# A bank table for transposed probabilities, and another order of SyncE's transfers, in an attention and two-MLP kernel

## The edit

The bank of a transposed tile comes from a table of ten entries, and `tiles_since` finds the last user of the bank in that table. SyncE's order in a head becomes: running sums of the head two on, queries and keys of the head three on, values of the next head, store of the head before.

```diff
+BANK = (0, 1, 2, 0, 1, 2, 1, 0, 1, 2)
...
         def pt_bank(p, i):
 
-            return (up[0], up[1], ps_pt[:])[(QT * p + i) % 3]
+            return (up[0], up[1], ps_pt[:])[BANK[QT * p + i]]
 
         def tiles_since(p, i):
 
             n = QT * p + i
-            return 3 if n >= 3 else n + 2 * QT - next(x for x in range(2 * QT - 1, -1, -1) if x % 3 == n % 3)
+            return next(k for k in range(1, 2 * QT + 1) if BANK[n - k] == BANK[n])
...
             def head_alone(m, p, first=False):
                 u = 2 * m + p
+                if exists(u + 2):
+                    load_sums(u + 2, p)
+                if exists(u + 3):
+                    load_qk(u + 3, 1 - p)
                 if exists(u + 1):
                     load_v(u + 1)
-                if exists(u + 3):
-                    load_qk(u + 3, 1 - p)
-                if exists(u + 2):
-                    load_sums(u + 2, p)
                 if not first:
                     store_head(*before(m, p))
```

## What the kernel has to compute

```python
def _attn_ref(q, k, v, s):              # q, k, v: 4 x 8 x 576 x 64, s: 4 x 8 x 576
    scores = (1 / np.sqrt(D)) * np.matmul(q, k.transpose(0, 1, 3, 2))
    cum = np.cumsum(np.maximum(s, 0.0), axis=-1)
    bias = -(cum[:, :, :, None] - cum[:, :, None, :])
    scores = np.where(causal, -1e9, scores + np.minimum(bias, 0.0))
    attn = softmax(scores)              # exp(scores - max) / (sum + 1e-9)
    return np.matmul(attn, v)

def _moe_ref(x, g_ln, w_ch1, w_ch2):    # x: 4 x 576 x 512
    xn = (x - mu) / np.sqrt(var + 1e-6) * g_ln
    return x + np.maximum(xn @ w_ch1, 0.0) @ w_ch2

def _moe2_ref(x, U, V, w_ch1, w_ch2):
    u = x + (x.transpose(0, 2, 1) @ U @ V).transpose(0, 2, 1)
    return u + np.maximum(u @ w_ch1, 0.0) @ w_ch2
```

## The kernel as it stood

| | |
|---|---|
| time, median of 3 | 1116.61 us |
| the profiled execution's time | 1116.53 us |
| its span | 1114.8 us |
| TensorE busy over the span | 1061.1 us (95%) |
| stretch 30 to 350 us (attention) | TensorE busy 284.12 of 320.00 us, granted clock 0.89 |
| same stretch, other engines | VectorE 194.74, ScalarE 186.97, GpSimd 193.20 us |
| stretch 350 to 1115 us (MLPs) | TensorE busy 757.91 of 765.00 us, granted clock 1.00 |

### Its profile

How to read it: one execution, slowest core, us unless ns; L and a number is a source line. 1 busy time by engine, 2 the same in 40 slices (tenths; PEclk the granted TensorE clock), 3 DMA queues, 4 the chain that set the end, 5 groups by cost and what they waited for, 6 DMA issues and landing times.

```text
span 1114.8 us, 19776 instructions
## 1 busy us (share of the span) xinstructions
PE 1061.1 (95%) x6776; PEld 922.8 (83%) x6776; DVE 733.5 (66%) x1513; ACT 497.3 (45%) x977; POOL 450.1 (40%) x473
## 2 busy tenths in 40 slices
PE   6889889898897999999999999999999999999998
PEld 4667667676787898889888889888988888888887
DVE  5565666557558768867867857976865856766532
ACT  4566666566444344444444434543423432433321
POOL 7677676677116423333424232333232423332100
PEclk9889898889898999999999999999999999999999
DMA  7654454545241321322231343432142233223141
GB/s 227 209 156 127 127 153 132 139 127 168 80 142 57 114 77 57 114 76 76 76 114 57 104 161 101 160 108 87 57 138 97 69 98 115 82 87 114 57 126 45
DMA packets 117861, 122.90 MB, mean 110 GB/s; under 512 B 44001, under 2 KB 84961, under 8 KB 117793
## 3 DMA queue, kind: packets, MB, share of 16 engines
q1 hardware_dynamic: 117792, 121.99, 35.2%
HBM read 103.01 MB, written 18.95 MB: 109 GB/s over the span
## 4 chain that ended last, share of the span: by engine, by line
PE 87%; DVE 3%; issue 3%; DMA 3%; SPq 1%; ACT 1%; POOL 1%; DVEq 0%; POOLq 0%; ACTq 0%
PE ps_up L707 10%; PE ps_up L708 9%; PE ps_up L709 9%; PE ps_acc L754 6%; PE ps_acc L753 6%; PE ps_acc L755 6%; PE ps_s L754 5%; PE ps_s L753 5%; PE ps_s L755 5%; PE ps_s L612 3%; DMA cum_b<-cum_dram 3%; PE ps_up L623 3%; PE ps_x L644 2%; PE ps_x L645 2%; PE ps_x L646 2%
## 5 line engine op out<-in xcount | busy, mean ns | idle before, releaser
L707 PE MATMUL ps_up<-z,w 128*128 128x256 f32 x896 | 255.8, 285 | 4.8 <-DVE z L1160 3.8
L709 PE MATMUL ps_up<-z,w 128*128 128x256 f32 x896 | 254.5, 284 | 0.0
L708 PE MATMUL ps_up<-z,w 128*128 128x256 f32 x896 | 254.5, 284 | 0.0
L547 POOL TENSOR_TENSOR w_f<-raw 128x256 f32<-128x256 f32 x64 | 69.0, 1079 | 409.0 <-DMA raw<-in_moe_w_ch 401.2
L707 PEld LDWEIGHTS ps_up<-z,w 128*128 128x128 f32 x896 | 172.3, 192 | 11.0 <-DVE z L1160 4.2
L708 PEld LDWEIGHTS ps_up<-z,w 128*128 128x128 f32 x896 | 172.5, 193 | 5.0
L709 PEld LDWEIGHTS ps_up<-z,w 128*128 128x128 f32 x896 | 172.8, 193 | 0.0
L753 PE MATMUL ps_acc<-w_hi,h 128*128 128x512 f32 x320 | 126.9, 397 | 1.9 <-DVE x_res L1186 1.9
L754 PE MATMUL ps_acc<-w_lo,h 128*128 128x512 f32 x320 | 126.8, 396 | 0.0
L755 PE MATMUL ps_acc<-w_hi,h 128*128 128x512 f32 x320 | 126.2, 394 | 0.0
L864 ACT ACTIVATE prob<-prob,neg_max 128x128 f32<-128x128 f32 (+4 forms) x160 | 96.1, 603 | 52.0 <-DVE neg_max L1059 47.6
(11 more groups left out here) (162 smaller groups left out, 2547.6 us busy)
## 6 DMA issues: line engine op xcount, KB each, us to landing
raw<-in_moe_w_ch SPq DMA_DIRECT2D x80, 512.0 KB, 3.6
qk_raw<-in_q SPq DMA_DIRECT2D x32, 288.0 KB, 2.8
qk_raw<-in_k SPq DMA_DIRECT2D x32, 288.0 KB, 3.1
cum_b<-cum_dram SPq DMA_DIRECT2D x32, 288.0 KB, 4.1
x_in<-x_dram SPq DMA_DIRECT2D x18, 512.0 KB, 4.5
u_dram<-x_in SPq DMA_DIRECT2D x9, 512.0 KB, 2.8
v_raw<-in_v SPq DMA_DIRECT2D x32, 128.0 KB, 2.2
w_f<-in_moe_w_ch SPq DMA_DIRECT2D x4, 1024.0 KB, 9.3
```

The lines of the kernel that those rows point to most:

```text
L547: pool.tensor_tensor(to[:, I5, 1], a21, a22, ALU.add).then_inc(s1_done, 1)
L707: nc.tensor.matmul(bank, w_hi, z_hi, start=(start and c == 0), stop=False, skip_group_check=True)
L708: nc.tensor.matmul(bank, w_hi, z_lo, start=False, stop=False, skip_group_check=True)
L709: last = nc.tensor.matmul(bank, w_lo, z_hi, start=False, stop=(stop and c == 1), skip_group_check=True)
```

## Timing with the edit

Change in run time: -4.5%.

The kernel after the change took 1066.34 us (median of 4 runs, 1064.97 to 1069.46) against 1117.17 us before (median of 4, 1112.95 to 1119.17). The ratio is 0.9554, with a 95% interval of 0.9519 to 0.9588: 50.8 us less.

A forecast was written before the change was run, and what follows sets the result against it. The prediction took TensorE to bound attention (284.12 of 320.00 us busy, clock 0.89), with the MLPs untouched. From 1117.17 us, 43 us saved less a few microseconds for new waits gave 1077 us, range 1067 to 1096.

The forecast's parts named there:

- That the first transpose of a p = 0 head waits for its bank: Attention, tiles 9 and 0 sharing bank 0: wait of 20.2 us in 15 heads, about 1.4 each; table makes reuse three back.
- That the clock falls behind the wait: TensorE behind that wait: half clock for a while, fifth tile's score matmuls 1.12 us in p = 0 heads against 0.61.
- That moving SyncE's transfers is worth nothing by itself: VectorE's 17.4 us of waits for running sums should go; counted as nothing, only keeps them from biting in shorter heads.
- the 43 us, 2.7 in each of 16 pairs: Attention: pair of 16.96 us falls to two heads of 7.1 us each, losing 2.7; 16 pairs lose 43 us.
- the two-back banks: Tiles 6 and 8 reuse banks two tiles back; tile 6 waits for tile 4's remainder, at most some 0.2 us.
- A few microseconds for new waits, GpSimd's above all: Allowance against the gain for waits that come up newly, GpSimd's above all: a few microseconds.

## Review

### Why the prediction was right, and what it had wrong

The forecast of 1077 us was 10.7 us too high; the measured 1066.3 lies 0.7 us under 1067, the lower end of the predicted range.

The main cause of the 50.8 us: ahead of the first transpose of a p = 0 head TensorE stood still for 1.43 us, 13 times in 15, and around the end of each such wait its clock fell to half for at least 3.4 us. Two things together made that wait: the transpose's PSUM bank was the one that the tile just before it had used, and VectorE, which frees the bank, was late because the running sums had landed late. Either of them taken away ends most of the cost. With the bank table alone the kernel took 1078.8 us, with the new order alone 1078.5 us, with both 1066.3, from 1116 to 1117.

- **That the first transpose of a p = 0 head waits for its bank, and that the table ends this.** Right. The last tile of a pair of heads (9) and the first of the next (0) shared a bank; with the table no such wait is left in the trace.
- **That the clock falls behind the wait and that this is lost time.** Right, and shown: with the wait filled by 19 useless matmuls and its length kept at 1.43 us, the granted clock behind it was 1.00 where it had been 0.55 on average over 3.70 us, and the time 1094.2 us against 1116.0. The two levels are in the rows: a matmul of 512 columns of the values' product took 0.43 us behind the wait (168.84 in the chain) and 0.23 in a p = 1 head (158.83), at a granted clock of 0.50 (168.36 to 169.27 us) and of 1.00 (157.00 to 161.00 us). Behind the 1.43 us of standing still the mean over 3.70 us is 0.55; over the 10.54 us after that, 10.37 of them busy, it is 1.00.
- **That moving SyncE's transfers is worth nothing by itself and only guards the shorter heads.** This is the step that was mis-sized. The prediction took some 7.1 us, the length of a p = 1 head, as that of a head without trouble, wrote that the pairs' length shows no extra term for the running sums, and counted nothing for them. There was a term, in two places. The p = 1 head was itself 0.39 us too long, since 6.73 is what heads have after the change: VectorE started the next head's first step late and TensorE waited for it. And VectorE ran its steps one behind the other from that late start on, so the remainder that frees the bank was late as well: with the sums early, and the bank collision left as it was, the wait fell from 1.43 to 0.56 us. With the sums not loaded at all it was 0.55. On top of the table the order is worth 1078.8 - 1066.3 = 12.5 us, where the prediction had nothing. That is about what the forecast of 1077 lacked. With the table alone the chain still went from the late load over VectorE to TensorE.
- **That the table earns the 43 us, 2.7 in each of 16 pairs.** Right for a pair, too much in all. With the table alone a pair of heads lasted 14.53 us, (212.17 - 66.83) / 10, where it had been 17.25: 2.72 less. But only 13 of the 16 pairs had a long wait, and alone it brought 37.2 us (1116.0 to 1078.8). That the forecast per pair fits so well is partly luck: it set a pair of 16.96 us, shorter than most, against twice 7.1 us, also less than the 14.53 that the table alone leaves. The order alone brought 37.5, and the two together 50.8, well short of their sum of 74.7: they are two ways out of the same long wait, and on top of the order the table is worth no more than 12.2 us (1078.5 - 1066.3). The clock's share, some 22 us by the filled wait, is saved by either, because behind the 0.56 us wait the clock stayed at 1.00.
- **That the two-back banks cost p = 1 heads up to 0.2 us.** Nothing of it is seen. p = 1 heads last 6.73 us like p = 0 heads.
- **A few microseconds for new waits, GpSimd's above all.** They cost nothing. GpSimd does wait anew, 9.2 us in all for the transfers of values (1.0 before), but in the 13.46 us of a pair TensorE is busy for 13.46.

Why the sums were late: their load stood behind the wait for the values' split, behind two transfers of values and two of queries and keys. In the kernel before it was issued at 141.65 us, 2.64 behind the first of these (139.01), and took 3.95 us more to land. VectorE started 0.36 us later, at 145.96. Moving it ahead of queries and keys only, with the table in place, left the time at 1082 us and VectorE's waits for it at 24.0 us; in that run the late store of finished heads held TensorE up as well, 9.2 us over 14 waits. Moving it ahead of the values' wait, with the old banks, gave 1077.7 us, all that the whole order gives there. What the place of queries and keys is worth together with the table wasn't tried.

What is left open: why a wait costs more than its length even at full clock. With the new order alone a wait of 0.56 us costs a pair 14.43 - 13.46 = 0.97 us. The first transpose and the small products behind it take 0.70 us there, 146.31 to 147.01, where a p = 1 head of the kernel before has 0.27, 157.66 to 157.93. Those 0.4 us fit the difference but weren't tested apart. With the wait filled they take 0.74 us, so the same 0.4 to 0.5 us stand in the kernel before. A pair's excess of 3.79 us (17.25 - 13.46) is then 1.43 of wait, 1.47 by the clock (17.25 - 15.78, the pair with the filled wait), some 0.4 ahead of the next pair's scores and some 0.5 of this kind.

### What to carry to other kernels

A wait of TensorE can have two prices, its length and what the clock loses behind it: here 1.43 us and 1.47 us in a pair of heads, while behind waits of 0.56 us the clock stayed at 1.00. Look at the granted clock just behind each repeated wait (0.55 here), and at the shape's duration there against elsewhere (0.43 and 0.23 us for 512 columns). When a wait is for an engine that does one step behind the other, ask what made that engine late before blaming the buffer: here a load queued behind another transfer's wait made up 0.87 of 1.43 us. Parts of a change that attack the same wait need not add up (37.2 and 37.5 us alone, 50.8 together), so time each alone before crediting one, and don't take the shorter of two alternating iterations as the floor (7.12 us here, where 6.73 was reached).

### What the runs showed of the hardware

That the clock fell to 0.50 at so short a standstill, 1.43 us, was in the trace of the kernel before; that this fall follows the standing still and was held off by useless work (a clock of 1.00 behind the filled wait) was shown by filling it, 21.8 us faster with 285 matmuls more in the count of instructions (7061 against 6776). With the new order alone a standstill of 0.56 us in every second head was not followed by a fall: the clock stayed at 1.00 for the rest of the pair, and over the whole of 60 to 240 us. Nor did it fall behind a single one of 1.26 us, ended at 40.8 us, in the kernel that doesn't load the running sums. Behind one of 1.43 us it read 0.55 over 3.70 us and 1.00 after that, and a fall came with each of the 13 of that length.

The wait that the trace names wasn't always the one that held. Of the 15 late starts of VectorE in p = 1 heads of the kernel before, 8 were put down to the running sums' load and 7 to a TensorE transpose (16.6 us in all); without the loads the wait for the bank fell to 0.55 us, with the loads moved ahead to 0.56, so the load stood behind the rest as well. Where the chain shows it, the load had landed 0.36 us before VectorE started (145.60 and 145.96, 179.83 and 180.19).
